# The low weight half of the last 64 input rows as two half-height products, gate and value side by side

### What is the reference?

```python
w = weight_gen - np.max(weight_gen, axis=-1, keepdims=True)   # (4, 4096, 8, 7)
w = np.exp(w)
w = w / (np.sum(w, axis=-1, keepdims=True) + 1e-09)
x_unf = x_pad[:, np.arange(S)[:, None] + np.arange(7)[None, :]]   # x_pad: 6 zero rows in front
x = np.einsum('bshk,bskhg->bshg', w, x_unf.reshape(B, S, 7, 8, 24)).reshape(B * S, 192)

g = x @ w_gate                                   # (16384, 192) @ (192, 1536)
silu = g * (1.0 / (1.0 + np.exp(-g)))
val = x @ w_val                                  # (16384, 192) @ (192, 1536)
return silu * val @ w_out                        # (1536, 192)
```

### Which lines change?

The second matmul of the tail, `tail_lo` by `xt_tail`, used all 128 rows of the array, which multiplied the low weights with both the high and the low part of the input. Now it uses 64 rows and multiplies them with the high part alone. Gate's low weights lie on partitions 0 to 63 of a single `tail_lo` and value's on 64 to 127; gate's input is the upper half of `xt_tail`, and value's is a copy of it on partitions 64 to 127 of a new tile `xt_twin`, which ScalarE writes once per group. The two matmuls stand one behind the other at the end of the slot's ten, so that gate is announced as ready there too, where before it was announced after its own five matmuls. The product of the low weights with the low input is left out of the sum.

```diff
 def split_xt_hi(act, g, par):
...
     last.then_inc(xt_hi_done, 1)
+    act.wait_ge(xt_hi_done, 2 * g + 2)
+    nc.scalar.copy(xt_twin[par][TAIL:P, :], xt_tail[par][0:TAIL, :]).then_inc(xt_twin_done, 1)
...
 def up(n, j, par, first):
...
-    for i, (dst, ready, taken) in enumerate(((gate_ps[b], gate_ready, silu_done),
-                                             (value_ps[b], value_ready, hid_done))):
+    for i, (dst, taken) in enumerate(((gate_ps[b], silu_done), (value_ps[b], hid_done))):
...
         nc.tensor.matmul(dst, tail_hi[i][:, cols], xt_tail[par][:], start=False, stop=False)
-        nc.tensor.matmul(dst, tail_lo[i][:, cols], xt_tail[par][:], start=False,
-                         stop=True).then_inc(ready, 1)
+    if j == 0:
+        pe.wait_ge(xt_twin_done, n + 1)
+
+    nc.tensor.matmul(gate_ps[b], tail_lo[0:TAIL, cols], xt_tail[par][0:TAIL, :],
+                     start=False, stop=True).then_inc(gate_ready, 1)
+    nc.tensor.matmul(value_ps[b], tail_lo[TAIL:P, cols], xt_twin[par][TAIL:P, :],
+                     start=False, stop=True).then_inc(value_ready, 1)
```

More of the change, by code:

```diff
@@ L110, in build @@
         tail_hi = [sb(f"tail_hi{i}", [P, F], F32R) for i in range(2)]
-        tail_lo = [sb(f"tail_lo{i}", [P, F], F32R) for i in range(2)]
+        tail_lo = sb("tail_lo", [P, F], F32R)
         down_w = sb("down_w", [P, MT, 2 * D], F32R)
@@ L126, in build @@
         xt_tail = [sb(f"xt_tail{i}", [P, GCOLS], F32R) for i in range(2)]
+        xt_twin = [sb(f"xt_twin{i}", [P, GCOLS], F32R) for i in range(2)]
         silu = [sb(f"silu{i}", [P, GCOLS]) for i in range(2)]
@@ L155, in build @@
         xt_split = sem("xt_split")
+        xt_twin_done = sem("xt_twin_done")
         gate_ready = sem("gate_ready")
@@ L179, in weight_pieces @@
         def weight_pieces():
+            every = slice(0, P)
             for c in range(WC):
@@ L183, in weight_pieces @@
                 for i in range(2):
-                    yield up_raw[i][:, cols], up_hi[i][:, cols], up_lo[i][:, cols]
-                    yield tail_raw[i][:, cols], tail_hi[i][:, cols], tail_lo[i][:, cols]
+                    half = slice(i * TAIL, (i + 1) * TAIL)
+                    yield up_raw[i][:, cols], up_hi[i][:, cols], up_lo[i][:, cols], every
+                    yield tail_raw[i][:, cols], tail_hi[i][:, cols], tail_lo[half, cols], half
                 if c == 0:
-                    yield down_raw[:], down_w[:, :, 0:D], down_w[:, :, D:2 * D]
+                    yield down_raw[:], down_w[:, :, 0:D], down_w[:, :, D:2 * D], every
         def split_xt_hi(act, g, par):
@@ L314, in _ @@
             done = 0
-            for raw, hi, lo in weight_pieces():
+            for raw, hi, lo, rows in weight_pieces():
                 done += 1
                 pool.wait_ge(weights_hi, done)
-                nc.gpsimd.tensor_tensor(lo, raw, hi, ALU.subtract).then_inc(weights_lo, 1)
+                nc.gpsimd.tensor_tensor(lo, raw[rows], hi[rows], ALU.subtract).then_inc(weights_lo, 1)
                 pool.wait_ge(weights_lo, done)
@@ L426, in _ @@
                 nc.scalar.activation(w, w, ACT.Exp).then_inc(exp_done, 1)
-            for n, (raw, hi, _) in enumerate(weight_pieces()):
+            for n, (raw, hi, _, _) in enumerate(weight_pieces()):
                 if n == 4:
```

### What does the profiler show before the change?

The page is one execution under the profiler, slowest core; times in us unless marked ns, Lnnn a source line. Parts: engine busy times, 40 slices in busy tenths (PEclk is TensorE's granted clock), DMA queues, the critical chain, the costliest instruction groups (busy, mean ns, idle before and its releaser), DMA issues.

```text
span 1400.6 us, 20078 instructions
## 1 busy us (share of the span) xinstructions
PE 1351.4 (96%) x7104; PEld 1182.2 (84%) x7104; DVE 998.3 (71%) x1372; ACT 514.3 (37%) x925; POOL 57.9 (4%) x45
## 2 busy tenths in 40 slices
PE   0988999999999999999999999999999999999998
PEld 0877788888888888888888888888888888888887
DVE  8879976766776766776766776766776766776753
ACT  3344333333333333433333333333333333333332
POOL 7311100000000000000000000000000000000000
PEclk9999999999999999999999999999999999999999
DMA  9000100110100110110110110110110110110000
GB/s 285 32 37 29 40 27 24 40 39 29 39 33 18 39 39 28 39 38 12 39 39 28 39 39 11 39 39 28 39 39 11 39 39 28 39 39 11 11 12 12
DMA packets 13534, 52.21 MB, mean 37 GB/s; under 512 B 1488, under 2 KB 5072, under 8 KB 13392
## 3 DMA queue, kind: packets, MB, share of 16 engines
q1 hardware_dynamic: 13520, 52.04, 11.0%
HBM read 39.45 MB, written 12.58 MB: 37 GB/s over the span
## 4 chain that ended last, share of the span: by engine, by line
PE 93%; DVE 5%; issue 1%; DMA 0%; POOL 0%; ACT 0%; SPq 0%; DVEq 0%; POOLq 0%
PE ps L391 20%; PE ps L369 13%; PE ps L377 12%; PE ps L370 12%; PE ps L373 12%; PE ps L378 12%; PE ps L393 9%; DVE attn L534 2%; DVE hid_lo L558 1%; PE ps L342 1%; DVE prod L529 1%; PE ps L346 0%; DVE hid L596 0%; DMA slab<-in_x 0%; DVE stat L578 0%
## 5 line engine op out<-in xcount | busy, mean ns | idle before, releaser
L596 DVE TENSOR_TENSOR hid<-ps,silu 128x512 f32<-128x512 f32 x384 | 265.2, 691 | 353.5 <-PE ps L378 348.7
L461 ACT ACTIVATE silu<-ps 128x512 f32<-128x512 f32 x384 | 229.7, 598 | 744.7 <-PE ps L378 740.1
L391 PE MATMUL ps<-down_w,hid_hi 128*128 128x384 f32 x1536 | 455.5, 354 | 4.4 <-DVE hid_lo L558 4.2
L393 PE MATMUL ps<-down_w,hid_lo 128*128 128x192 f32 x1536 | 385.5, 251 | 0.0
L369 PE MATMUL ps<-xt_hi,up_hi 128*128 128x512 f32 x768 | 312.7, 407 | 0.6 <-ACT xt_hi L193 0.3
L391 PEld LDWEIGHTS ps<-down_w,hid_hi 128*128 128x128 f32 x1536 | 288.9, 188 | 20.9 <-DVE hid_lo L558 5.9
L393 PEld LDWEIGHTS ps<-down_w,hid_lo 128*128 128x128 f32 x1536 | 292.8, 191 | 14.7
L377 PE MATMUL ps<-xt_tail,tail_hi 128*128 128x512 f32 x768 | 304.0, 396 | 0.1
L370 PE MATMUL ps<-xt_hi,up_lo 128*128 128x512 f32 x768 | 303.1, 395 | 0.0
L373 PE MATMUL ps<-xt_lo,up_hi 128*128 128x512 f32 x768 | 302.7, 394 | 0.3 <-DVE xt_lo L547 0.3
L378 PE MATMUL ps<-xt_tail,tail_lo 128*128 128x512 f32 x768 | 300.1, 391 | 0.0
(11 more groups left out here) (40 smaller groups left out, 347.2 us busy)
## 6 DMA issues: line engine op xcount, KB each, us to landing
slab<-in_x SPq DMA_DIRECT2D x30, 960.0 KB
out<-out_sb SPq DMA_DIRECT2D x32, 384.0 KB, 2.3
probs<-in_weight_gen SPq DMA_DIRECT2D x1, 3136.0 KB, 15.1
slab<-in_x SPq DMA_DIRECT2D x2, 840.0 KB
down_raw<-in_moe_w_out SPq DMA_DIRECT2D x1, 1152.0 KB, 9.9
up_raw<-in_moe_w_gate SPq DMA_DIRECT2D x4, 192.0 KB, 8.8
tail_raw<-in_moe_w_gate SPq DMA_DIRECT2D x8, 96.0 KB, 8.7
up_raw<-in_moe_w_val SPq DMA_DIRECT2D x4, 192.0 KB, 8.5
```

Source lines behind the costliest of these rows:

```text
L391: nc.tensor.matmul(down_ps[:, t, 0:2 * D], hid_hi[j % RING][:, rows], w, start=j == 0, stop=False)
L393: last = nc.tensor.matmul(down_ps[:, t, 0:D], hid_lo[j % RING][:, rows], w[:, 0:D], start=False, stop=j == MT - 1)
L461: nc.scalar.activation(silu[j % 2][:], gate_ps[bank(par, j)], ACT.Silu).then_inc(silu_done, 1)
L596: nc.vector.tensor_tensor(hid[j % RING][:], value_ps[bank(par, j)], silu[j % 2][:], ALU.mult).then_inc(hid_done, 1)
```

### How fast was the old version?

| quantity | value |
|---|---|
| time, median of 3 runs | 1402.26 us (1401.02 to 1402.32) |
| span of the profiled execution (the page gives no other time of it) | 1400.6 us |
| TensorE matmuls busy | 1351.4 us, 96% |
| TensorE weight loads busy (they overlap the matmuls) | 1182.2 us, 84% |
| VectorE busy | 998.3 us, 71% |
| ScalarE busy | 514.3 us, 37% |
| GpSimd busy | 57.9 us, 4% |
| DMA, mean rate | 37 GB/s |

### What was expected?

TensorE was taken to bound the kernel. From 1402 us, 88 us was subtracted for paired halves and 38 us added for second-half weights and height changes, giving 1352 us, range 1310 to 1441 us.

### Faster or slower?

Run time went up by 4.1%.

The changed kernel takes 1460.03 us, median of four runs (1459.12 to 1461.18), against 1402.29 us before (1401.02 to 1402.34). The ratio is 1.0406 with a 95% interval of 1.0391 to 1.0421: 57.7 us slower, or 57.7 / 384 = 0.150 us per slot. The time was forecast at 1352 us, and it lies above the range as well.

The account below looks back on a forecast made before the run.

Parts of the forecast that it names:

- Side by side: Two low tail matmuls, 384 pairs: halves working at once replace one full matmul, saving 0.23 us per slot, 88 us at most.
- The price of the changes of height: Each slot on TensorE: 0.10 us charged for the second half's weights and going to half height and back, 38 us.
- The other side: Each height change empties TensorE's array, exposing 0.16 us twice per slot, 0.33 paid for 0.23 gained: 1440 us; chance one in three.
- Room on the other engines, the late gate and the copy: VectorE waits 353.5 us, ScalarE's copy runs beside the transposes' aftermath, gate's readiness about 1.2 us later costs nothing on the path.

### Why was the prediction wrong?

The prediction said that TensorE sets the time, that the two half-height matmuls would run at the same time, that this is worth the step of one full matmul, 0.23 us per slot or 88 us, and that 0.10 us per slot, 38 us, would be paid back for the second half's weights and for going between full and half height. It gave 1352 us. The kernel took 1460.03 us.

**Side by side: right.** The two halves start within 0.01 us of each other. With value's half taken out the kernel took 1461.15 us, no less than with both, so the second half costs nothing and two matmuls take the time of one, as forecast, for a gain of 0.23 us per slot before any price of the changes.

**The price of the changes of height: the step that failed.** This term was 0.10 us per slot, and it measures 0.39 us. The main cause of the slower kernel is that TensorE goes from 128 rows to 64 and back in every slot, 768 changes, and each costs about 0.19 us: 0.09 us in which nothing starts behind the last matmul of the old height, and 0.10 us for a weight load that is not done ahead. The traces show the four parts. The last full matmul is followed after 0.32 us instead of 0.23 (0.09). The pair's weight loads start with its matmuls, where other loads of the slot start 0.08 to 0.23 us ahead, each with the start of the matmul before its own, and its matmuls have 498 ns instead of 391 (0.10). With the pair issued twice the second pair is followed by full height after 0.32 us instead of 0.23 (0.09). And the first full matmul behind the half-height ones has its own load unhidden, 0.29 us to its successor instead of 0.17; over the four of a slot the mean goes from 0.191 to 0.217 us (0.10). So 0.39 us is paid and 0.23 us gained, 0.16 us per slot, or 61 us over 384 slots; 57.7 us were measured, and the groups of the middle give 0.155 us per slot.

Three runs isolate it. With the two matmuls at full height and all else as changed the kernel took 1402.40 us, ratio 1.0007 (0.9998 to 1.0017) to the kernel before. With the pair issued twice in a row, more work and the same number of changes, the kernel took 1550.57 us, 0.24 us more per slot (0.25 in groups of the middle), about what one full-height matmul takes. With the same matmuls but the halves apart, the same work and twice the changes, it took 1691.85 us, and a group of the middle went from 43.77 to 51.37 us, 0.63 us per slot. That is the 0.39 us of two more changes and 0.24 us for the half that no longer runs beside the other. The last two are single runs, and what they show is far above the spread of a few us between runs of one kernel.

**Where the 0.10 us came from.** It was read from two weight loads of the down projection that stood 0.11 us apart. That distance is close to each unhidden load here. But it was charged once per slot, for the second half's weights and both changes together. The second half pays nothing, because its load runs beside the first, and a load is exposed at each of the two changes, 0.20 us together; the two waits, 0.18 us together, were left out.

**The other side: nearer, and priced low.** The strongest way to a slower kernel was that each change empties the array, at 0.39 - 0.23 = 0.16 us each, for 1440 us; it had one chance in three. (Its sum takes 0.33 us for twice 0.16; with 0.32 it ends at 1437 us.) It had the direction and put the price on the change of height, where it lies. A change costs 0.19 us, made of 0.09 us of waiting, less than supposed, and 0.10 us of weight load, which that sum did not have; that its total is only 20 us low is so in part luck. The Trainium skill, page "TensorEngine Tiling (Array Packing)", section "Key Properties", says that a change of the tiling mode drains TensorE while a change of tile alone does not. The traces agree as far as times can show it: 0.32 us from start to start at a change of height, 0.003 us from the first half to the second, and 0.23 us from pair to pair once the first load is taken off. The chances should have leaned to that side: against a gain of 0.23 us, two changes break even at 0.115 us each, and the one row at hand for a single part of a change, the weight load, already had 0.11.

**Room on the other engines, the late gate and the copy: right.** With order, gate and copy left as changed and only the height put back, the kernel took 1402.40 us. The reason given, that each bank is taken again only two slots on, has an exception: a group's last slot takes the banks of the slot just before it, and not of the one two before. But the down projection and the transposes stand between them, and no step there is longer than before (the first matmul behind the transposes is followed after 0.31 us, against 0.32).

### What carries over to other kernels?

Two half-height matmuls on the two halves of the array run at once, but what the pair saves, one step of a full matmul (0.23 us at 512 columns here), has to pay for a change of height in and one out, 0.39 us together. In this kernel a stay at half height with one pair loses 0.16 us; a stay with two pairs that replace four full matmuls would by the same steps gain 0.07 us (estimate, 0.46 - 0.39), and by whole groups only 0.02: the kernel with two pairs has groups 46.82 - 41.91 = 4.91 us longer than the kernel before, 0.41 us per slot, for two more full matmuls that are worth 0.43. No run tried it. So half-height work has to be gathered before it is worth a change. Before splitting the array, count the changes of height per unit of work, not the matmuls saved, and look in the trace for weight loads that start with their own matmul.

### What did the runs show of the hardware?

- A lone matmul of 64 rows amid full ones costs as much as a pair (1461.15 against 1460.03 us), 0.59 us per slot, and so more than two full ones of the same 512 columns (0.43 us). Fewer rows did not make a matmul shorter: a second pair in the same stay added 0.23 us to the steps around it, as a matmul of 128 rows does.
- Weight loads run ahead of the matmul in progress at either height, on the same rows of the array too: with two pairs in a row the second load for rows 0 to 63 starts 0.10 us after the first matmul on those rows and 0.23 us ahead of its own. The Trainium skill, page "TensorE: Matmul & The Clock Gate", section "The mechanism", says in one place that a weight load overlaps matmuls in flight only where the row group differs, and in another that a load for the background weight buffer is pulled ahead too. These traces differ from the first, and the measurement decides; they are in keeping with the second, though they do not show which buffer a load goes to. What stops a load from running ahead here is a change of height.
- The recorded duration of a matmul holds its unhidden weight load: 498 against 391 ns at half height, and 0.45 against 0.33 us for the first full matmul behind the pair. Whether the 0.09 us of waiting is the array running empty can't be seen in the trace, as ends of matmuls are modelled; that it belongs to the change of height is what the runs show.
